# Reordering exponentials, row maxima and one transpose in the last stage of an attention, experts and SoLU kernel

### What is the reference?

```python
def _moe2_ref(x, w_in, w_out, g_ln):      # x 2304 x 512, w_in 512 x 1024, w_out 1024 x 512
    h = x @ w_in
    h_max = np.max(h, axis=-1, keepdims=True)
    e = np.exp(h - h_max)
    sm = e / (np.sum(e, axis=-1, keepdims=True) + 1e-09)
    solu = h * sm
    mu = np.mean(solu, axis=-1, keepdims=True)
    var = np.mean((solu - mu) ** 2, axis=-1, keepdims=True)
    ln = (solu - mu) / np.sqrt(var + 1e-06) * g_ln
    return (ln @ w_out).astype(np.float32)
```

### Which lines change?

The change touches only orders on three engines.

- TensorE: `turn_ln(2p-1)`, the transposes of the odd tile of the pair before, move from behind `output(2p-2, 0)` to behind m3, for all pairs alike.
- ScalarE: the exponential of the odd tile 2p+1 moves from behind the next pair's m1 copy to the end of pair p, ahead of `ln_high_part(2p-1)`; the exponential of the even tile moves ahead of it.
- VectorE: the maximum of the odd tile moves to directly behind `wide_c12`, and `ln_low_part(2p-1)` from ahead of `wide_c21(p)` to behind that maximum, at the head of the next turn of the loop.

```diff
@@ ScalarE
             for p in range(TP):
                 copy_hm1(p)
-                if p >= 2:
-                    exponentials(2 * p - 1)
                 copy_c11(p)
                 if p >= 2:
                     ln_high_part(2 * p - 2)
                 if p + 1 < TP:
                     y_copy(p + 1)
                     y_cast_rows(p + 1)
-                if p == 1:
-                    exponentials(1)
                 if p >= 2:
                     copy_out(2 * p - 3)
                 if p + 1 < TP:
                     y_cast_sums(p + 1)
+                exponentials(2 * p)
                 if p == 1:
                     ln_high_part(0)
                 elif p >= 2:
+                    copy_out(2 * p - 2)
+                exponentials(2 * p + 1)
+                if p == 1:
+                    copy_out(0)
+                if p >= 1:
                     ln_high_part(2 * p - 1)
-                exponentials(2 * p)
-                if p >= 1:
-                    copy_out(2 * p - 2)
-                if p == 1:
-                    ln_high_part(1)
-            exponentials(TT - 1)
             copy_out(TT - 3)
@@ VectorE
             wide_c12(0)
+            maximum(1)
 
             product_part(0)
+            moments(0)
             wide_u2(1)
-            moments(0)
             variance(0)
-            maximum(1)
             wide_u3(1)
             normalise(0)
             product_part(1)
             wide_c22(1)
+            moments(1)
             wide_c21(1)
+            maximum(2)
             ln_low_part(0)
-            moments(1)
+            variance(1)
             wide_c12(1)
-            variance(1)
-            maximum(2)
             normalise(1)
+            maximum(3)
 
             for p in range(2, TP):
+                ln_low_part(2 * p - 3)
                 product_part(2 * p - 2)
-                if p == 2:
-                    ln_low_part(1)
                 moments(2 * p - 2)
                 variance(2 * p - 2)
-                maximum(2 * p - 1)
                 normalise(2 * p - 2)
...
                 wide_u3(p)
                 wide_c22(p)
-                ln_low_part(2 * p - 1)
                 wide_c21(p)
                 maximum(2 * p)
                 wide_c12(p)
-
+                maximum(2 * p + 1)
+
+            ln_low_part(TT - 3)
             product_part(TT - 2)
             moments(TT - 2)
             variance(TT - 2)
-            maximum(TT - 1)
             normalise(TT - 2)
@@ TensorE
                 hidden(p, "m7")
                 if p >= 2:
                     output(2 * p - 2, 0)
-                    turn_ln(2 * p - 1)
                 hidden(p, "m5")
                 hidden(p, "m4")
...
                 if p == 1:
                     output(0, 0)
                     output(0, 1)
-                    turn_ln(1)
+                if p >= 1:
+                    turn_ln(2 * p - 1)
             output(TT - 3, 0)
```

### What does the profiler show before the change?

How to read it: one execution, slowest core, us unless ns; L and a number is a source line. 1 busy time by engine, 2 the same in 40 slices (tenths; PEclk the granted TensorE clock), 3 DMA queues, 4 the chain that set the end, 5 groups by cost and what they waited for, 6 DMA issues and landing times.

```text
span 1193.3 us, 16755 instructions
## 1 busy us (share of the span) xinstructions
PE 1169.8 (98%) x6194; PEld 1042.4 (87%) x6194; DVE 642.3 (54%) x1155; ACT 428.4 (36%) x928; POOL 369.2 (31%) x333
## 2 busy tenths in 40 slices
PE   7999999999999999999999999999999999999997
PEld 6999999888999989989989989889889877888886
DVE  7888887654343534334443434453434478567764
ACT  6777887332323221113311112321112354433422
POOL 5666784252414300004300004400003453423410
PEclk9999999999999999999999999999999999999998
DMA  7777774675572404071505062604034100000000
GB/s 172 174 193 190 183 185 127 266 242 209 186 282 68 170 11 174 1 255 54 203 1 185 1 212 62 212 27 151 35 116 158 54 1 9 27 19 26 27 18 36
DMA packets 98740, 140.97 MB, mean 118 GB/s; under 512 B 40816, under 2 KB 69488, under 8 KB 98544
## 3 DMA queue, kind: packets, MB, share of 16 engines
q1 hardware_dynamic: 98672, 140.06, 37.1%
HBM read 105.16 MB, written 26.03 MB: 110 GB/s over the span
## 4 chain that ended last, share of the span: by engine, by line
PE 90%; DVE 3%; ACT 3%; DMA 2%; POOL 1%; issue 1%; SPq 0%; DVEq 0%; POOLq 0%; ACTq 0%
PE s L1643 35%; PE outp L1511 25%; PE s L1511 14%; PE ring L1511 11%; PE ring L1522 3%; PE ring L1777 1%; ACT ptr_h L852 1%; DVE ptr_l L1140 1%; PE s L1720 1%; ACT pr L847 1%; DMA r_scratch<-rt_sb 0%; DMA qb<-q_hl 0%; DMA r_sb<-r_scratch 0%; DVE probs_n L1292 0%; DVE ln_l L1405 0%
## 5 line engine op out<-in xcount | busy, mean ns | idle before, releaser
L1643 PE MATMUL s<-xr,w1s 128*128 128x384 f32 x2016 | 381.4, 336 | 0.3 <-DVE u L1342 0.3
L1643 PEld LDWEIGHTS s<-xr,w1s 128*128 128x128 f32 x2016 | 354.7, 188 | 15.0 <-DVE u L1342 0.7
L992 ACT ACTIVATE hid_h<-u 128x384 fp32r<-128x384 f32 x96 | 50.5, 526 | 381.9 <-DVE u L1342 260.6
L706 POOL TENSOR_TENSOR sums<-stage 128x256 f32<-128x256 f32 x20 | 14.7, 737 | 390.3 <-DMA stage<-in_moe_w 265.3
L1643 PE MATMUL s<-w1s,yop_h 128*128 128x512 f32 x252 | 86.3, 400 | 3.6 <-DVE h_b L1386 1.9
L1511 PE MATMUL s<-k_h,qb 128*128 128x288 f32 (+8 forms) x320 | 75.4, 325 | 7.6 <-DVE qb L1220 5.7
L847 ACT ACTIVATE pr<-s,neg_max 128x576 f32<-128x576 f32 (+2 forms) x144 | 75.0, 525 | 20.7 <-DVE neg_max L1133 17.3
L988 ACT ACTIVATE hid_h<-s 128x384 fp32r<-128x384 f32 x48 | 23.6, 491 | 153.2 <-PE s L1643 153.2
L1342 DVE TENSOR_TENSOR u<-s,u 128x384 f32<-128x384 f32 x48 | 26.7, 556 | 94.9 <-PE s L1643 94.9
L1511 PE MATMUL ring<-w_h,hid_h 128*128 128x512 f32 x192 | 76.7, 399 | 0.0
L1253 DVE TENSOR_TENSOR u<-s,m 128x384 f32<-128x384 f32 x48 | 26.7, 557 | 92.7 <-PE s L1643 92.7
(11 more groups left out here) (162 smaller groups left out, 2425.3 us busy)
## 6 DMA issues: line engine op xcount, KB each, us to landing
xr<-x_stash SPq DMA_DIRECT2D x77, 768.0 KB, 6.0
stage<-in_moe_w SPq DMA_DIRECT2D x64, 256.0 KB, 5.1
x_stash<-x_tmp SPq DMA_DIRECT2D x12, 768.0 KB, 4.4
qb<-q_hl SPq DMA_DIRECT2D x30, 288.0 KB, 5.3
x_stash<-xr SPq DMA_DIRECT2D x1, 5376.0 KB, 16.8
k_raw<-in_k SPq DMA_DIRECT2D x16, 288.0 KB, 3.3
q_over<-in_q SPq DMA_DIRECT2D x16, 288.0 KB, 3.9
r_sb<-r_scratch SPq DMA_DIRECT2D x32, 144.0 KB, 3.2
```

Of the source, the lines that this page charges most:

```text
L706: pool.tensor_tensor(s1, a21, a22, ALU.add).then_inc(w1_sums, 1)
L992: act.activation(hid[slot][0][:, :], source[:, :], ACT.Relu).then_inc(hid_high, 1)
L1643: last = pe.matmul(target, x, y, start=start and i == 0, stop=stop and i == 2, skip_group_check=True)
```

### What were the times without the change?

| | |
|---|---|
| time, median of 3 | 1193.82 us (1193.12 to 1195.17) |
| the profiled execution: time, span | 1195.17 us, 1193.3 us |
| TensorE busy over the span | 1169.8 us (98%) |
| VectorE, ScalarE, GpSimd busy | 642.3, 428.4, 369.2 us |
| TensorE busy, 1010 to 1160 us | 150.0 of 150 us |
| TensorE idle for `ln_l`, 950 us to the end | 3.4 us in 2 waits, the longest 2.4 us |

### What did the forecast say?

TensorE was taken to set the end, busy in every slice from 1010 to 1160 us, so late operands are paid in full. 1193.8 + 27 (stalls, start, end) + 3 (clock at the end) + 8 (clock in loop): near 1230 us, range 1216 to 1243.

### Faster or slower?

The edit cost 4.0% of the run time.

| | before | after |
|---|---|---|
| time, median | 1193.53 us (1193.12 to 1195.17, 4 runs) | 1241.37 us (1241.10 to 1241.87, 4 runs) |
| ratio, 95% interval | | 1.0398 (1.0381 to 1.0417) |
| profiled execution: time, span | 1195.17, 1193.3 us | 1237.95, 1236.2 us |
| TensorE busy, idle (span less busy) | 1169.8, 23.5 us | 1184.7, 51.5 us |

The change costs 48 us. The same 6194 matmuls keep TensorE busy 14.9 us longer, and it idles 28.0 us longer: these two are the whole difference of the profiled spans, 42.9 us. The profiled execution is 3.4 us quicker than the median of the others; its mean granted clock was 0.985, theirs 0.981.

What follows compares the result with a forecast made beforehand.

Steps and rivals of the forecast that it cites:

- The stalls: Behind m3, a chain of about 5.4 us against 2.3 us of TensorE work: 3.1 us idle in six pairs, 19 us.
- the costly move: On TensorE, turn_ln(2p-1) going from before m5 to behind m3, with only the next m1 before output(2p-1, 0).
- the start: At the first pairs: a slightly later start costs about 1 us, a larger stall at p = 1 2 us more.
- falls of the clock in the loop: Stalls in the pairs may lower the granted clock, 2.9 us a time; half of them would add 8 us.
- the end: output(TT-3) no longer covers the statistics of tile TT-2, about 4.7 us; its longer stall lowers the clock, 2.8 us.
- its middle case: In the loop, half of the 3.1 us stalls lower the clock, adding 8 us: near 1230 us.
- The forecast's case of six falls: In the loop, every one of the six stalls lowers the clock, 2.9 us a time: 1241 us.
- the larger stall at the second tile: At p = 1 the maximum is early; the stall grows from 1.0 to about 2.9 us, 2 us more.
- The way to the other side: Earlier exponentials shorten the end, maximum hidden, only start and end idle in play: about 1191 us; chance of faster 0.04.

### Why was the prediction right, and where its account failed?

The time was forecast at 1230 us (1216 to 1243), slower with 0.93, and came out at 1241.4, near the upper end. The main cause of the measured outcome: ScalarE executes the exponential of the odd tile ahead of the high copy of the odd tile of the pair before, and that exponential needs a maximum that exists only behind m3. With the copy put ahead of that exponential, and nothing else, the kernel took 1209.9 us for 1241.4: 31.5 of the 47.8 us.

- The stalls. The forecast was a chain of about 5.4 us behind m3 (last combination, maximum, exponential, high copy, low part) beside 2.3 us of TensorE work, so 3.1 us idle in each of six pairs. The trace has 5.46 us and 3.2 us, six times, 19.2 us. This was right, because each link had a measured duration in the old trace and the new order on each engine fixed the sequence.
- The naming of the costly move. The prediction called the move of the transposes behind m3 the costly one. This step failed. With that move alone undone the kernel took 1248.9 us, 7.5 us more than with it, since the output still came 5.5 us behind m3 and the transposes no longer covered 0.87 us of it. On the old kernel the same move alone did cost, 1229.0 for 1193.0 us, through VectorE, where the low part stood ahead of the second combination that the next m1 needs; the change had removed this very path. What a move costs depends on what the other two engines keep behind it. The sum held since it was made from the whole chain and not from the move that was named.
- The sum of the terms. The forecast's terms are 3 us for the start, 19 for the six stalls, 8 for falls of the clock in the loop and 7.5 for the end, near 38 us, which gives 1231.8 and was called near 1230. By the chain of the profiled execution they were 7.5, 19.2, 11.7 and 4.3 us, together 42.7 of the 42.9 us between the spans. Two terms were too small and one too large, so part of the closeness is luck. The median is another 3.4 us above the profiled execution.
- The clock. The forecast took three falls in six as its middle case, 8 us, and left the question open. Five of six stalls brought a fall in the profiled execution. Against the 3.02 us of the output without a fall they cost 1.4 to 2.7 us each, about 10 us, less than the 2.9 us a time of the forecast; the other 1.6 us of the 11.7 are the 0.27 us by which an output behind a stall is longer even without a fall. With the stalls filled by 19.6 us of useless products the clock beside them stayed at 1.00 and the time was 1228.0 us, 13.4 less. The forecast's case of six falls gave 1241 us, the measured time, but by chance: it had each fall dearer and the start cheaper than they were.
- The start. It was put at 1 us, plus 2 us for the larger stall at the second tile. The first output of the stage started 3.1 us later than before and then ran for 8.46 instead of 5.76 us, most of it at a granted clock of 0.50, and the second tile's output started 7.5 us later in all. The stall at the second tile grew from 0.97 to 2.65 us, near the forecast. With the first pair's order alone put back the time was 1235.0 us, 6.3 less. The 1 us had no sum behind it: the maximum (1.23 us) and the exponential (1.25 us) of tile 2 both came into the chain ahead of the first output, and the stall that they lengthened lowered the clock.
- The end. It was put at 4.7 us of delay and 2.8 us of clock. From the end of the last m3 to the first output of tile TT-2 it took 16.1 us for 9.5, but the rest then took 1.4 us less than before, since it ran faster behind it: 5.2 us together, and 4.3 when the 0.9 us of transposes that left the stretch ahead of m3 is taken off. The term was too large by 2 to 3 us.
- The way to the other side, that the earlier maximum and exponentials would be hidden and the start and end shortened, did not come about in any run: the waits for the low part rose from 3.4 to 33.7 us.

The trace of the kernel before showed the answer in one place: TensorE was busy for all of the 150 us from 1010 to 1160 us, and none of its waits behind 950 us was for an exponential. An exponential made ready sooner had nothing to give there.

The Trainium skill, in "TensorE: Matmul & The Clock Gate", section "What's actually happening", says that the array's clock has two states, 1.2 and 2.4 GHz, and that recent activity decides between them. This case agrees: behind 3.2 us without a matmul the granted clock was 0.50, and in the same place with matmuls it was 1.00. That one of six such stalls brought no fall, this case does not explain.

### What carries over to other kernels?

On an engine that works in order, look at what an instruction waits for before putting it ahead of another: an exponential that waits for the newest product delays a copy whose data lie ready, and the consumer of the copy pays for the whole chain. Price a reorder of several engines as one chain from the last product to its consumer, against the work that the bottleneck engine has in the same stretch, and name no single move as the culprit before that is done. Where the bottleneck is TensorE, a stall like these, of 2.4 to 3.2 us, should be priced at up to twice its length, since the work behind it may run at half the clock.

### What did the runs show of the hardware?

- A stall of the same length does not always lower the clock: of six of 3.2 us one had no fall (the output behind it took 3.02 us), while behind two the output took 5.49 us and behind three about 4.5 us. The wait of 2.65 us at the second tile brought none (3.03 us), and in the kernel before one of 2.4 us behind a row of transposes did (5.49 us). The stalls of 1.0 us brought none in any pair of the kernel with the copy ahead: 3.01 us each time.
- Even without a fall the twelve matmuls behind an idle stretch occupy 0.27 us more in the chain (3.01 for 2.74 us), once in each pair. No run shows the reason.
- Added matmuls can pay: 14 repeated products, 19.6 us of work, in stalls that were there anyway made the kernel 13.4 us faster.
